# Second scores with each head's packed values four times side by side, tails on 64 partitions, products of ones at the start, and another order in a batch

**Profile.** One profiled execution on the slowest core, in us unless ns is written; L12 is line 12 of the kernel. 1 busy time (PEld: TensorE's weight loads), 2 busy tenths in 40 slices (PEclk: granted clock), 3 DMA queues, 4 the chain that ended last, 5 costly groups with the idle time before them and its releaser, 6 DMA issues.

```text
span 1790.8 us, 27422 instructions
## 1 busy us (share of the span) xinstructions
PE 1767.4 (99%) x10285; PEld 1541.3 (86%) x10285; DVE 918.4 (51%) x1365; ACT 718.2 (40%) x1586; POOL 624.8 (35%) x392
## 2 busy tenths in 40 slices
PE   8999999999999999999999999999999999999999
PEld 6788888988988898898889889888988888888887
DVE  3544764455445445544544554454455655555555
ACT  3355436453444344345434434543442322222222
POOL 1245444444434444443444444344432011111100
PEclk8779999999999999999999999999999999999999
DMA  6602111111111111111111111111110000000002
GB/s 196 194 13 71 36 36 36 36 48 47 35 47 35 35 35 48 46 35 47 35 35 35 48 45 36 46 35 35 35 35 24 13 24 24 24 24 23 0 0 105
DMA packets 70689, 78.82 MB, mean 44 GB/s; under 512 B 5872, under 2 KB 58096, under 8 KB 70640
## 3 DMA queue, kind: packets, MB, share of 16 engines
q1 hardware_dynamic: 70640, 78.15, 16.1%
HBM read 73.42 MB, written 4.72 MB: 44 GB/s over the span
## 4 chain that ended last, share of the span: by engine, by line
PE 96%; DVE 2%; ACT 1%; issue 0%; DMA 0%; DVEq 0%
PE PS L1154 93%; PE PS L1170 2%; DVE acc L1015 1%; PE PS L1437 0%; DVE gate L992 0%; ACT g_raw L611 0%; ACT first_raw L611 0%; DVE stat L878 0%; DMA k_raw<-k_dram 0%; DVE gate L978 0%; DVE stat L855 0%; DVE second L879 0%; ACT a_parts L611 0%; DVE a_parts L900 0%; DVE stat L889 0%
## 5 line engine op out<-in xcount | busy, mean ns | idle before, releaser
L1154 PE MATMUL PS<-w_hi,h_hi 128*128 128x512 f32 x1440 | 563.6, 391 | 1.2 <-DVE acc L1015 1.2
L1154 PE MATMUL PS<-w_hi,h_lo 128*128 128x512 f32 x1440 | 561.0, 390 | 0.0
L1154 PE MATMUL PS<-w_lo,h_hi 128*128 128x512 f32 x1440 | 560.8, 389 | 0.0
L1020 DVE SCALAR_TENSOR_TENSOR acc<-PS,gate,acc 128x512 f32<-128x512 f32 x504 | 378.0, 750 | 267.1 <-PE PS L1154 267.1
L1154 PE MATMUL PS<-a_parts,g_parts 128*128 128x288 f32 x3072 | 440.5, 296 | 0.6 <-DVE h_lo L1001 0.6
L744 ACT ACTIVATE h_hi<-PS 128x576 fp32r<-128x576 f32 x256 | 166.9, 652 | 676.1 <-PE PS L1154 675.4
L1154 PEld LDWEIGHTS PS<-a_parts,g_parts 128*128 128x128 f32 x3072 | 421.9, 189 | 5.7 <-DVE h_lo L1001 1.1
L611 ACT ACTIVATE g_raw<-PS 32x256 f32<-32x256 f32 x992 | 372.4, 375 | 14.3 <-PE PS L1154 0.4
L1001 DVE SCALAR_TENSOR_TENSOR h_lo<-PS,h_hi 128x576 fp32r<-128x576 f32 x256 | 194.0, 758 | 328.3 <-ACT h_hi L744 328.3
L1154 PEld LDWEIGHTS PS<-w_hi,h_lo 128*128 128x128 f32 x1440 | 270.3, 188 | 57.7
L1154 PEld LDWEIGHTS PS<-w_hi,h_hi 128*128 128x128 f32 x1440 | 270.4, 188 | 57.3 <-DVE acc L1015 3.8
(11 more groups left out here) (124 smaller groups left out, 1138.9 us busy)
## 6 DMA issues: line engine op xcount, KB each, us to landing
stage<-moe_w_dram SPq DMA_DIRECT2D x96, 512.0 KB, 4.9
k_raw<-k_dram SPq DMA_DIRECT2D x8, 512.0 KB, 6.3
q_raw<-q_dram SPq DMA_DIRECT2D x8, 512.0 KB, 5.3
v_raw<-v_dram SPq DMA_DIRECT2D x8, 512.0 KB, 6.1
stage<-moe_w_in_dram SPq DMA_DIRECT2D x16, 256.0 KB, 2.7
stage<-moe_w_out_dram SPq DMA_DIRECT2D x8, 512.0 KB, 3.2
out_dram<-acc SPq DMA_DIRECT2D x16, 256.0 KB, 2.2
p_twice<-p_dram SPq DMA_DIRECT2D x8, 64.0 KB, 4.5
```

Source lines behind the costliest of these rows:

```text
L1020: return nc.vector.scalar_tensor_tensor(out=dst, in0=y, scalar=share, in1=dst, op0=ALU.mult, op1=ALU.add)
L1154: return nc.tensor.matmul(dst, lhsT, rhs, start=start, stop=stop)
```

**Timings so far.**

| what | value |
|---|---|
| time, median of 3 | 1788.09 us (1788.05 to 1793.12) |
| profiled execution: its time, its span | 1792.59 us, 1790.8 us |
| TensorE busy (matmul, weight load) | 1767.4 us (99%), 1541.3 us (86%) |
| VectorE, ScalarE, GpSimd busy | 918.4, 718.2, 624.8 us |
| mean granted TensorE clock | 0.984 of full speed |
| second scores, 128 tokens, mean of one instruction, batches 0 and 2 | 395 ns (x128) |
| the same, batches 1 and 3 | 328 ns (x128) |

**Reference program.**

```python
def attention(q, k, v, p):                       # B 4, H 8, S 576, D 64; p has 32 packed queries a head
    p_packed = softmax_attention(p, k, v)        # softmax(p k^T / 8) v: 32 x 64 a head ("first scores", then "packed")
    return softmax_attention(q, p_packed, p_packed)   # 576 x 32 scores a head ("second scores")

x = attention(...).transpose(0, 2, 1, 3).reshape(2304, 512)
gates = sinkhorn(exp(x @ w_gate - max))          # 8 rounds over 8 experts
x = sum(gates[:, e] * (relu(x @ w1[e]) @ w2[e]) for e in range(8))    # F 1024
h = relu(x @ w_in)                               # 2048
out = (s * h * h + b) @ w_out
```

**Modification.** The second scores of the two 128-token chunks write each head's 32 packed values four times side by side, as a moving operand of 128 columns that repeats the same 32; the next head overwrites the three surplus copies (one half of the partitions goes through the heads upwards, the other downwards). The two tails of 32 tokens, which lay in two column ranges on 32 partitions, lie on 64 partitions: the keys are laid out so that the two tails are neighbours, the values are loaded so, and tail products, exponents and transposes are done once instead of twice. Ten products of ones are issued ahead of the first keys. Within a batch the three units of e1 come first and the packed products right behind them; the second weights of the batch before are turned in three places, the last two after the queries. The second scores wait for the copy of the packed values by a semaphore of its own. ScalarE's, VectorE's and GpSimd's orders follow. In the last batch one part of the first expert's products moves between the second scores.

```diff
     MAIN = P * RUN
     TAIL = (S - MAIN) // 2
     CHUNKS = [(0, P), (P, P), (2 * P, TAIL)]
+    PARTS = [(0, P, 2 * H), (2 * H * NPACK, P, 2 * H), (4 * H * NPACK, 2 * TAIL, H)]
     NC = len(CHUNKS)
     UNITS_IN = NC * 2
     SCALE = 1.0 / float(D) ** 0.5
...
         stat2 = [sb(f"stat2_{i}", [P, NC, 3, 2 * H], scope=attn) for i in range(2)]
-        SIZES = dict(kT=(H, SPAN), qT=(H, SPAN), e1=(QUADS, S), e1T=(QUADS * (RUN + 2), P), a2=(NC, 2 * H * NPACK))
+        SIZES = dict(kT=(H, SPAN + TAIL), qT=(H, SPAN), e1=(QUADS, S), e1T=(QUADS * (RUN + 1), P),
+                     a2=(1, 5 * H * NPACK))
         second = sb("second", [P, sum(a * c for a, c in SIZES.values())], scope=attn)
         attn.close()
 
...
             for b in range(1, B):
-                order += parts("e", b, [0]) + parts("a", b - 1, [0]) + parts("p", b + 1, [0])
-                order += parts("e", b, [1]) + parts("a", b - 1, [1]) + parts("k", b + 1, [0])
-                order += parts("e", b, [2]) + parts("a", b - 1, [2]) + parts("k", b + 1, [1, 2])
-                order += parts("pp", b, [0]) + parts("k", b + 1, [3, 4, 5]) + parts("q", b + 1, range(6))
+                order += parts("e", b, range(3)) + parts("p", b + 1, [0]) + parts("a", b - 1, [0])
+                order += parts("k", b + 1, [0]) + parts("pp", b, [0]) + parts("k", b + 1, range(1, 6))
+                order += parts("q", b + 1, range(4)) + parts("a", b - 1, [1])
+                order += parts("q", b + 1, [4, 5]) + parts("a", b - 1, [2])
             order += parts("a", B - 1, range(NC))
             return order
 
...
 
         def scores2_of(b, c):
             at = s2_bank(b, c) * BANK + BANK - H * NPACK
-            return PS[0:CHUNKS[c][1], at:at + 2 * H * NPACK]
+            _, rows, groups = PARTS[c]
+            return PS[0:rows, at:at + groups * NPACK].rearrange("s (h n) -> s h n", n=NPACK)
+        def weights2_of(b, c):
+            at, rows, groups = PARTS[c]
+            return a2[b % 2][0:rows, 0, at:at + groups * NPACK].rearrange("s (h n) -> s h n", n=NPACK)
+        def stat2_of(b, c, which):
+            _, rows, groups = PARTS[c]
+            return stat2[b % 2][0:rows, c, which, 0:groups]
+        def by_group(stats, c):
+            _, rows, groups = PARTS[c]
+            return stats.unsqueeze(2).to_broadcast([rows, groups, NPACK])
 
         def shifted(Q, n):
...
 
         def keys_of(b, n):
-            return part_of(kT[b % 2], n // NC, n % NC), heads(n % NC)
+            Q, c = n // NC, n % NC
+            quad = kT[b % 2][:, 4 * Q:4 * Q + 4, :]
+            if c < NC - 1:
+                return quad[:, :, TAIL + c * P:TAIL + (c + 1) * P], heads(c)
+            ends = [quad[:, :, 0:TAIL], quad[:, :, SPAN:SPAN + TAIL]]
+            return ends, heads(c)
 
         def queries_of(b, n):
             return part_of(qT[b % 2], n % QUADS, n // QUADS), heads(n // QUADS)
...
 
+            def load_values(bb):
+                for Q in range(QUADS):
+                    load_quad(v_raw, v[bb], Q, v_in)
+                for r in range(2):
+                    sp.dma_start(v_raw[1][r * TAIL:(r + 1) * TAIL, :, :],
+                                 v[bb, :, MAIN:S, :].rearrange("h (p c) d -> c p h d", c=2)[r]).then_inc(v_in, 16)
             def load_queries(bb):
 
                 src = p[bb].rearrange("(u h) n d -> (h n) u d", h=4)
...
                 src = full(unit)[:, 0:QUADS * P]
-                copy(ppT[i][:], src)
+                copy(ppT[i][:], src).then_inc(ppT_ready, 1)
                 copy(pp_parts[0:HALF, :, b * NPACK:(b + 1) * NPACK],
                      src[0:HALF, :].rearrange("d (h n) -> d h n", n=NPACK)).then_inc(evacuated(unit), 1)
 
...
-                i, rows = b % 2, CHUNKS[c][1]
                 dve.wait_ge(s2_full, b * NC + c + 1)
-                scores = scores2_of(b, c).rearrange("s (h n) -> s h n", n=NPACK)
-                top2 = stat2[i][0:rows, c, 0, :]
+                scores, top2 = scores2_of(b, c), stat2_of(b, c, 0)
                 link(nc.vector.tensor_reduce(top2, scores, AX.X, ALU.max))
-                nc.vector.tensor_tensor(a2[i][0:rows, c, :].rearrange("s (h n) -> s h n", n=NPACK), scores,
-                                        top2.unsqueeze(2).to_broadcast([rows, 2 * H, NPACK]),
-                                        ALU.subtract).then_inc(s2_taken, 1)
+                nc.vector.tensor_tensor(weights2_of(b, c), scores, by_group(top2, c), ALU.subtract
+                                        ).then_inc(s2_taken, 1)
 
             def inverse2(b, c):
                 if b < 0:
                     return
-                i, rows = b % 2, CHUNKS[c][1]
                 dve.wait_ge(e2_ready, b * NC + c + 1)
-                total, inverse = stat2[i][0:rows, c, 1, :], stat2[i][0:rows, c, 2, :]
-                link(nc.vector.tensor_reduce(total, a2[i][0:rows, c, :].rearrange("s (h n) -> s h n", n=NPACK),
-                                             AX.X, ALU.add))
+                total, inverse = stat2_of(b, c, 1), stat2_of(b, c, 2)
+                link(nc.vector.tensor_reduce(total, weights2_of(b, c), AX.X, ALU.add))
                 link(nc.vector.tensor_scalar(total, total, EPS, None, ALU.add))
...
 
+            pe.wait_ge(ones_ready, 1)
+            for n in range(10):
+                mm(bank(PPB, P), ones[:], ones[:])
             pe.wait_ge(consts_ready, 2)
             units = [0]
...
                         rows = slice(r * HALF, (r + 1) * HALF)
-                        last = mm(bank(S1B + r, SPAN)[out_rows, :], pT[i][rows, h * NPACK:(h + 1) * NPACK],
-                                  kT[i][rows, h, :])
+                        at = (S1B + 1) * BANK - (1 - r) * SPAN
+                        last = mm(PS[out_rows, at:at + SPAN], pT[i][rows, h * NPACK:(h + 1) * NPACK],
+                                  kT[i][rows, h, (1 - r) * TAIL:(1 - r) * TAIL + SPAN])
                 last.then_inc(s1_full, 1)
 
             def turn_e(b, n):
                 i = b % 2
                 pe.wait_ge(e1_ready, b * QUADS + (2 if n else 1))
                 if n < 2:
-                    parts = [e1[i][:, n, r * SPAN + c * P:r * SPAN + (c + 1) * P] for r in range(2) for c in range(2)]
+                    upper = SPAN + TAIL
+                    parts = [e1[i][:, n, r * upper + c * P:r * upper + (c + 1) * P] for r in range(2) for c in range(2)]
                 else:
-                    parts = [e1[i][:, Q, r * SPAN + 2 * P:(r + 1) * SPAN] for Q in range(QUADS) for r in range(2)]
+                    parts = [e1[i][:, Q, 2 * P:SPAN + TAIL] for Q in range(QUADS)]
                 transposes("e", b, n, [(j * P, part) for j, part in enumerate(parts)])
 
             def packed(b):
 
                 i, (main, tail) = b % 2, v_raw
-                pe.wait_ge(v_in, (b + 1) * 48)
+                pe.wait_ge(v_in, (b + 1) * 64)
                 wait_evacuated(pe, [UNITS.index(("e", b, part)) for part in range(3)])
                 if b:
                     pe.wait_ge(gw_ready, b * 2)
                 for Q in range(QUADS):
-                    for j in range(RUN + 2):
+                    for j in range(RUN + 1):
                         for hq in range(4):
                             h, out_rows = 4 * Q + hq, slice(hq * NPACK, (hq + 1) * NPACK)
                             cols = slice(hq * NPACK, (hq + 1) * NPACK)
@@ -1237,10 +1281,8 @@
                                 token = 2 * (j % 2) + j // 2
                                 weights_, values = e1T[i][:, Q * RUN + j, cols], main[:, h, token * D:(token + 1) * D]
                             else:
-                                token = j - RUN
-                                weights_ = e1T[i][0:TAIL, QUADS * RUN + Q * 2 + token, cols]
-                                values = tail[:, h, token * D:(token + 1) * D]
-                            last = mm(bank(PPB)[out_rows, Q * D:(Q + 1) * D], weights_, values, j == 0, j == RUN + 1)
+                                weights_, values = e1T[i][0:2 * TAIL, QUADS * RUN + Q, cols], tail[:, h, :]
+                            last = mm(bank(PPB)[out_rows, Q * D:(Q + 1) * D], weights_, values, j == 0, j == RUN)
                 last.then_inc(pp_full, 1)
 
             def turn_packed(b):
...
                 if c == 0:
-                    wait_evacuated(pe, [UNITS.index(("pp", b, 0))] + [UNITS.index(("q", b, j)) for j in range(UNITS_IN)])
+                    pe.wait_ge(ppT_ready, b + 1)
+                    wait_evacuated(pe, [UNITS.index(("q", b, j)) for j in range(UNITS_IN)])
                 if b == B - 1 and c == 1:
                     wait_evacuated(pe, range(LAST - 3, LAST))
                 elif b == B - 1 and c == 2:
...
+                        h = step if r else H - 1 - step
                         rows = slice(r * HALF, (r + 1) * HALF)
-                        at = (s2_bank(b, c) + r) * BANK + (1 - r) * (BANK - H * NPACK) + h * NPACK
```

(153 more changed lines are left out.)

1 line of the change is left out of this document (removed).

**Estimate beforehand.** TensorE, busy 99% of the span, was taken as the bound, much of its attention time at half clock. Gains of 3, 4, 9, 6 and 3 make 25 us, 3 back: 1788 - 22 = 1766 us, range 1754 to 1779.

**Outcome.** Faster: a run takes 0.68% less time than it did.

| kernel | median (runs) | ratio to the kernel before, 95% interval |
|---|---|---|
| before, measured with the change | 1792.43 us (5) | 1 |
| changed | 1779.05 us (1775.66 to 1780.35, 5) | 0.9932 (0.9914 to 0.995) |

The kernel is faster by 0.5 to 0.9%. The median moved by 13.4 us against the runs beside it and by 9.0 against the 1788.09 of before. The kernel before scatters widely (1782.1 to 1793.9 us in all its runs), and its mean granted clock with it: 0.983 with 1793.78 us, 0.993 with 1782.47. So executions differ in where the clock falls.

The account below looks back on a forecast made before the run.

Parts of the forecast that it names:

- That the clock bounds the attention: Attention: TensorE is busy 99% of the span, and much of its time there is a clock at half speed.
- fourfold streaming stays near 2 us a chunk: Second scores: 128 columns instead of 32 stay near 2 us at the full clock, the row halves running side by side.
- the other side of the forecast: Second scores: halves not side by side, eight chunks from 2.0 to 3.6 us at least, 13 us; about 1798; slower 0.03.
- Tails and order: 3: Attention: joined tails halve the tail products (0.4 us a batch), the new order hides part of the waits; 3 us together.
- Last batch and first hidden products: Last batch from 92.75 us and first hidden products: 13 to 20 us at half clock in all; gain 6 us.
- The start: Ahead of the keys: products of ones fill idle 4.6 us, full clock earlier; about 3 us, the rest caught by loads.
- Batch 0: Batch 0 behind its softmax: a gain of 4 us.
- Batch 2: Batch 2, nearly all at the low clock at 29.5 us, comes down to batch 1's length: a gain of 9 us.
- The small parts: Joined tails take away half of the tail products, 0.4 us a batch; products of ones bring the full clock earlier.

**Why the prediction was right in its sign and wrong in its size.**

**Main cause.** The kernel got faster, and by less than forecast, because a gain and a loss stand in the same change. The gain: the second scores of the 128-token chunks stream 128 columns instead of 32. With that alone undone the changed kernel took 1789.0 us, as long as before, against 1779.1. The wider operand costs 0.1 us a chunk at the full clock (2.06 for 1.97 us). In batch 0 of the changed kernel the granted clock, at 0.50 when the first fourfold chunk began at 23 us, was back at 1.00 at 27 us; with thin ones it fell in that chunk, at 22 us, and came back at 39. Behind the second scores of batches 1 and 2 it did not fall; with thin ones, in the same order, it did. The loss: the new order of units took 8.3 us away; with the order of before and all else of the change the kernel took 1770.8 us. A second gain stands behind that loss: in the order of before, with thin second scores, the joined tails, the products of ones and the semaphore of the packed values alone brought 1788.7 to 1778.0 us. In the new order they bring nothing without the fourfold streaming.

From 4 us to the start of the first hidden products (the columns: length; busy us and instructions of PE, PEld, DVE, ACT, POOL; granted clock; DMA share; GB/s), first the kernel before:

```profile
4.00:114.00 110.00, 97.44 (x1268) 78.98 (x1268) 50.22 (x115) 46.47 (x112) 23.09 (x19) 0.76 0.55 159
```

The changed kernel:

```profile
4.00:102.30 98.30, 81.63 (x1198) 64.89 (x1197) 45.51 (x114) 48.49 (x124) 21.87 (x19) 0.86 0.61 175
```

The changed kernel with thin second scores:

```profile
4.00:111.40 107.40, 94.14 (x1198) 75.53 (x1197) 44.81 (x111) 48.36 (x124) 21.89 (x19) 0.73 0.56 162
```

The changed kernel with the order of before:

```profile
4.00:91.80 87.80, 70.73 (x1198) 56.78 (x1197) 47.39 (x115) 45.77 (x120) 21.81 (x19) 0.98 0.68 196
```

Read the first busy figure and the clock together. The last three do the same 1198 matmul instructions of the attention but for their width, and their busy time goes 94.1, 81.6, 70.7 us as the clock goes 0.73, 0.86, 0.98. Length less busy time, TensorE's idle time, is 12.6, 16.7, 13.3 and 17.1 us in the four. It is larger in the two with the higher clock, which fits a faster TensorE that waits more for the others. So in these executions what is won is busy time, mostly by the higher clock, and the sum of the waits wins nothing. The fourth row is the fastest of four executions, 3.2 us under their median.

The clock of the first row is too high. The profile shows 1.00 for the start of the kernel before, but the tiles there take as long as behind 24 us, where it shows 0.50:

```profile
9.49 1.97 PE L1170 MATMUL PS<-ident,k_raw 128*128 128x128 f32 x8
...
27.27 1.97 PE L1170 MATMUL PS<-ident,k_raw 128*128 128x128 f32 x8
```

**That the clock bounds the attention, and that fourfold streaming stays near 2 us a chunk: right.** The two halves of rows do stream side by side; the other side of the forecast (3.6 us a chunk, about 1798 us; its 1788 and 13 us make 1801) did not come. The Trainium skill, "TensorE: Matmul & The Clock Gate", section "What's actually happening", has the clock depend on how busy TensorE has lately been; the traces agree, down to the two levels 0.50 and 1.00.

**"Tails and order: 3", the step that failed.** The prediction put the joined tails and the new order together at a gain of 3 us and let the new order hide part of the waits. The runs show the order as a cost, 8.3 us with fourfold and 11.0 with thin second scores. Without it the kernel took 1770.8 us, within 5 us of the forecast 1766. The order gathers what was two pauses of 0.8 us at the start of a batch into one of 1.6. ScalarE has the exponent of the tail ahead of the copy of the turned second weights; the exponent waits for VectorE (L920), the copy goes behind it, VectorE subtracts (L938), and only then is the bank free that TensorE needs for the last turned second weights. VectorE and ScalarE in that place of the changed kernel (start, duration, engine, line):

```profile
58.61 0.42 DVE L920 TENSOR_TENSOR second<-PS,stat 64x256 f32<-64x256 f32 x1
...
59.06 0.42 ACT L682 ACTIVATE second<-second 64x256 f32<-64x256 f32 x1 [0.37 <-DVE second L920]
...
59.38 0.57 ACT L642 ACTIVATE a_parts<-PS 128x512 fp32r<-128x512 f32 x1
...
59.99 0.69 DVE L938 TENSOR_TENSOR a_parts<-PS,a_parts 128x512 fp32r<-128x512 f32 x1 [0.96 <-ACT a_parts L642]
```

The clock fell at 61.3 us, just behind one such pause, and at 81.8, within the other. In the traces of the changed kernel with thin second scores and without products of ones at the start, which have these pauses too, it also fell in both places, within the pause or at most 2 us behind it. With the pause filled by products of ones it stayed at 1.00 in both, and the kernel took 1775.7 us. So the pause there had its part in the fall. That it explains all 8.3 us is not shown: at the same mean clock of 0.995 one execution of the changed kernel took 1775.7 and one in the old order 1772.6 us. What these 3 us are stays open.

**Last batch and first hidden products, 6 us forecast: 2.6.** It counted on a full clock, and got 10 us at half clock (82 to 92 us) from the pause ahead of it on, then 1.37 us of waiting for GpSimd ahead of the hidden products and 3 us more at half clock in them.

**The start, 3 us forecast: 0.9 in this execution.** The products of ones do bring the full clock by the second part of the keys, but they hold the keys back from 4.65 to 5.49 us, the rest waits on copies, and in this execution the clock fell at 17 us. Where it did not fall there, the forecast came: the second scores of batch 0, at 23.90 us before, start at 21.17 with the order of before in the changed kernel, at 20.70 with the second scores thin as well, and at 21.40 in the changed kernel with thin second scores, which has the same start:

```profile
21.17 2.06 PE L1185 MATMUL PS<-ppT,acc 64*128 64x128 f32 x32 [0.26 <-ACT ppT L642]
```

```profile
20.70 3.23 PE L1185 MATMUL PS<-ppT,acc 64*128 64x32 f32 x32 [0.26 <-ACT ppT L642]
```

Without the products of ones the kernel took 1778.0 us, so over whole runs in this order they bring nothing that can be measured.

**Batch 0, 4 us forecast: 2.8. Batch 2, 9 us forecast: 7.8.** The forecast for batch 2 read it as nearly all at the low clock; the clock is low in 21 of its 29.5 us. With fourfold streaming alone, at the full clock throughout, it still took 23.4 us and not the 20.2 of batch 1.

**The small parts were worth more than forecast.** With the joined tails, the products of ones and the semaphore of the packed values alone (the order of before, thin second scores) the kernel took 1778.0 us beside 1788.7 of before. With fourfold streaming alone, batch 2 at the full clock took 23.4 us; with these three added, still in the old order, 20.4 at the same clock. The rows for that batch, first without the three:

```profile
61.61:84.98 23.37, 17.97 (x316) 14.10 (x317) 13.92 (x34) 10.68 (x25) 9.70 (x8) 1.00 0.60 165
```

```profile
56.07:76.42 20.35, 16.76 (x296) 13.33 (x297) 13.18 (x34) 10.49 (x27) 9.36 (x8) 1.00 0.66 186
```

TensorE has 1.2 us less to do and idles 3.6 instead of 5.4 us. The forecast counted 0.4 us a batch. Of the 1.8 us less idling, 1.6 are two gaps of 0.60 and 0.98 us in the kernel without the three, for which the profile shows nothing that TensorE waited for, so they are not shown to come from the tails or the semaphore. How the 10.7 us of the three divide was not tried.

**What to carry to other kernels.**

Where TensorE's granted clock is at one half in a stretch of small products, widen the moving operand as long as the pace of the instructions hardly changes: here 128 columns instead of 32 cost 5% at the full clock (64 for 61 ns an instruction) and were worth 7 to 12 us of 1790, alone in the kernel before 5 to 9. An order that gathers short pauses into one is judged by the clock behind it, not by the sum of the waits. And a change of several parts needs the parts apart: this one held gains of 17 to 20 us, of which one of its parts had taken back 8.

**What the runs showed of the hardware.**

- The clock fell at pauses of TensorE of 1.4 to 1.6 us among small work, in both places in each of three traces. Two of 0.8 us with four transposes between did not bring it down in the old order, but 0.8, 0.2 and 0.9 us at the same place of the kernel before did (at 65 us). With fourfold streaming alone 0.8 and 1.3 us there did not, nor did 1.54 us at 87 us. So no length of a pause decides it alone. The Trainium skill, "TensorE: Matmul & The Clock Gate", section "HAM oscillation — how this bites in real kernels", sees it fall in long waits for loads; here it fell at short ones too, and the measurement decides.
- Where it falls differs between executions of one kernel: a mean clock of 0.983 with 1793.8 us and of 0.993 with 1782.5 us for the kernel before. Its scatter of 12 us is as large as the gain of the change, so a mean clock belongs beside each time, and one trace of a kernel shows one case of several.
- The granted clock reads 1.00 for the first 15 us of all eight traces, also where the pace is that of half clock: eight turned key tiles at 9.49 us of the kernel before took 1.97 us under 1.00, as long as under 0.50 at 27 us, and 1.04 at the full clock at 52 us. The pace is the check there.
- Products of 64 rows in the two halves of the array ran side by side: 32 instructions of 128 columns took 2.06 us, 64 ns each, where products of ones of 128 columns over the whole array took 133 (1.60 us for twelve instructions at the full clock) and transposes 130 (1.04 us for eight in the kernel before).
